# Block 1's probabilities go through VectorE squares and quadrant DMAs instead of TensorE transposes

## The edit

`BY_PE` goes from 2 to 1, so only block 0 is transposed by TensorE. In iteration 0 VectorE transposes block 1's four probability tiles into squares in slots 5 (two tiles), 6 and 7, and SyncE issues the 16 moves when all four are done. ScalarE makes the high parts of the six chunks in slots 11 to 13 (before: 7 to 9), GpSimd makes the low parts there (before: VectorE, in slots 7 to 9), and TensorE multiplies with the values in slots 12 to 15 (before: 8 to 10).

```diff
--- before.py
+++ after.py
@@ -58,7 +58,7 @@
 BLOCK_SLOT = {2 * t + 3: t for t in range(SUB)}
 
 
-BY_PE = 2
+BY_PE = 1
 SQ = 32
 QUADS = P // SQ
 MOVES = QUADS * QUADS
@@ -66,8 +66,9 @@
 
 FIRST_SCORE = {0: 0, 1: 1, 3: 2, 4: 3}
 FIRST_EXP = {1: 0, 2: 1, 4: 2, 5: 3}
-FIRST_TRANSPOSE = {7 + i: (2 * i, 2 * i + 1) for i in range(KC // 2)}
-FIRST_VALUE = {8 + i: (2 * i, 2 * i + 1) for i in range(KC // 2)}
+FIRST_BLOCK = {5: (0, 1), 6: (2,), 7: (3,)}
+FIRST_SPLIT = {11 + i: (2 * i, 2 * i + 1) for i in range(KC // 2)}
+FIRST_VALUE = {12: (0,), 13: (1, 2), 14: (3, 4), 15: (5,)}
 NEXT_SCORE = {9 + 2 * t: t for t in range(SUB - 1)}
 NEXT_EXP = {10 + 2 * t: t for t in range(SUB - 1)}
 NEXT_NORMALISE = {11 + 2 * t: t for t in range(SUB - 1)}
@@ -167,7 +168,6 @@
         attn = ctx.enter_context(nc.psum_tensor("attn", [P, 2 * TB], F32))
         scores = attn[:, 0:KEYS]
         x_sum = attn[:, 0:TB]
-        probsT = attn[:, TB:2 * TB]
 
 
 
@@ -189,7 +189,7 @@
 
         def probsT_of(a, k):
 
-            return first_probsT[k] if a == 0 else (probsT, sum2)[k % 2]
+            return first_probsT[k]
 
         def score_buffers(a):
 
@@ -267,7 +267,7 @@
             def move_squares(a):
 
                 sp.wait_ge(squares_ready, SUB * (a - BY_PE + 1))
-                sp.wait_ge(pT_split, KC * a)
+                sp.wait_ge(pT_split, KC * (a + 1) - KC)
                 if isinstance(a, int) and a == BY_PE:
                     sp.wait_ge(w1i_split, QUARTERS)
                     sp.wait_ge(w2i_split, 1)
@@ -279,6 +279,7 @@
             def iteration(j, do):
                 if do.first:
                     load_queries(2)
+                    move_squares(1)
                 if do.split_q:
                     load_queries(j + 3)
                 if do.mlp2_end:
@@ -324,8 +325,7 @@
 
             def iteration(j, do):
                 for s in range(FC):
-                    if do.values and not do.first and s in SPLIT_SLOT:
-                        k = SPLIT_SLOT[s]
+                    for k in FIRST_SPLIT.get(s, ()) if do.first else (SPLIT_SLOT[s],) if do.values and s in SPLIT_SLOT else ():
                         pool.wait_ge(pT_hi_done, KC * (j + 1) + k + 1)
                         nc.gpsimd.tensor_tensor(by_quad(pT_lo[k]), pT_raw[k], by_quad(pT_hi[k]).bitcast(F32),
                                                 ALU.subtract).then_inc(pT_split, 1)
@@ -435,7 +435,7 @@
                     if do.first:
                         if s in FIRST_EXP:
                             exponentials(1, FIRST_EXP[s])
-                        for k in FIRST_TRANSPOSE.get(s, ()):
+                        for k in FIRST_SPLIT.get(s, ()):
                             transposed_hi(1, k)
                         if s == NEXT_Q_SLOT:
                             split_queries(2)
@@ -588,8 +588,8 @@
                             normalise(1, FIRST_EXP[s])
                         if s in FIRST_SCORE:
                             row_max(1, FIRST_SCORE[s])
-                        for k in FIRST_TRANSPOSE.get(s, ()):
-                            transposed_lo(1, k)
+                        for t in FIRST_BLOCK.get(s, ()):
+                            transpose_squares(1, t)
                         if s in NEXT_EXP:
                             guard_sum(2, NEXT_EXP[s])
                             invert_sum(2, NEXT_EXP[s])
@@ -647,9 +647,9 @@
             def score(a, t):
                 if t == 0:
                     pe.wait_ge(q_split, a + 1)
-                if t == 0 and isinstance(a, int) and BY_PE <= a <= BY_PE + 1:
+                if t == 0 and isinstance(a, int) and 2 <= a <= 3:
                     pe.wait_ge(exp_done, SUB * a)
-                elif t >= score_buffers(a) and not (isinstance(a, int) and a == BY_PE and t == SUB - 1):
+                elif t >= score_buffers(a) and not (isinstance(a, int) and a == 2 and t == SUB - 1):
                     pe.wait_ge(exp_done, SUB * a + t - score_buffers(a) + 1)
                 ts = slice(t * P, (t + 1) * P)
                 for lo, hi in ((0, TB), (TB, KEYS)):
@@ -660,8 +660,6 @@
             def transpose(a, k):
                 if k == 0:
                     pe.wait_ge(probs_ready, SUB * (a + 1))
-                elif a == 1 and k >= 2:
-                    pe.wait_ge(pT_split, KC * a + k - 1)
                 for t in range(SUB):
                     last = nc.tensor.transpose(probsT_of(a, k)[:, t * P:(t + 1) * P],
                                                probs[t][:, k * P:(k + 1) * P], ident[:])
@@ -752,7 +750,7 @@
                     if s == 0:
                         pe.wait_ge(x2_hi_done, j)
                     if isinstance(j, int) and n == 0:
-                        pe.wait_ge(exp_done, SUB * (BY_PE + 1) - 1)
+                        pe.wait_ge(exp_done, SUB * 3 - 1)
                     banks = h2_banks(do)
                     back = HBANKS if s < HBANKS else len(banks)
                     if not (isinstance(j, int) and n < back):
@@ -803,9 +801,6 @@
                         values(j + 1, VALUE_SLOT[s], j + 3 if do.attend else NB)
                     if do.mlp1 and s >= LAG1:
                         mlp1_out(s - LAG1)
-                    if do.first:
-                        for k in FIRST_TRANSPOSE.get(s, ()):
-                            transpose(1, k)
                     if do.mlp2 and do.mlp2_end and s in late_slot:
                         mlp2_out(j - 2, late_slot[s])
                     if do.mlp2 and s >= lag2:
```

## What the kernel has to compute

```python
kv_pool = kv.reshape(B, H // 4, 4, W // 4, 4, C).mean(axis=(2, 4))   # 768 keys
kv_flat = kv_pool.reshape(B, -1, C) @ w_sr                           # k = v
s = (q @ k.T) / sqrt(C)                                              # 12288 x 768, C = 128
a = exp(s - s.max(-1)); a /= a.sum(-1) + 1e-9
x = a @ v
h = x @ w_in                                                         # 128 x 2048
x = maximum(0.01 * h, h) @ w_out                                     # 2048 x 128
h = x @ w2_in
g = where(h >= 1, h, where(h <= -1, 0, (h + 1) ** 2 / 4))
out = g @ w2_out
```

## Baseline

| | |
|---|---|
| median of three runs | 1341.33 us |
| the profiled execution's span | 1338.9 us |
| TensorE busy | 1310.7 us, 98% |
| VectorE busy | 1057.5 us, 79% |
| ScalarE busy | 944.5 us, 71% |
| GpSimd busy | 789.9 us, 59% |
| chain that ended last | PE 95%, DVE 2%, SPq 1% |

### One profiled run, no edit

The page is one execution under the profiler, slowest core; times in us unless marked ns, Lnnn a source line. Parts: engine busy times, 40 slices in busy tenths (PEclk is TensorE's granted clock), DMA queues, the critical chain, the costliest instruction groups (busy, mean ns, idle before and its releaser), DMA issues.

```text
span 1338.9 us, 20349 instructions
## 1 busy us (share of the span) xinstructions
PE 1310.7 (98%) x5792; PEld 1065.6 (80%) x5792; DVE 1057.5 (79%) x1620; ACT 944.5 (71%) x1691; POOL 789.9 (59%) x556
## 2 busy tenths in 40 slices
PE   5989999999999999999999999999999999999998
PEld 4768888888888888888888888888888888888886
DVE  6678878778788787787887878878778788787776
ACT  2567768678677686786776867767768677676666
POOL 2616376574673765746747657467476574674646
PEclk9999999999999999999999999999999999999999
DMA  9002220211202202112022021120220201202000
GB/s 363 17 3 55 61 56 8 63 32 31 63 0 63 55 8 63 29 33 63 0 63 55 8 63 26 36 63 0 63 55 8 63 23 39 52 4 55 2 7 16
DMA packets 26424, 59.11 MB, mean 44 GB/s; under 512 B 6688, under 2 KB 6816, under 8 KB 25760
## 3 DMA queue, kind: packets, MB, share of 16 engines
q1 hardware_dynamic: 26400, 58.81, 15.9%
HBM read 17.89 MB, written 6.29 MB: 18 GB/s over the span
## 4 chain that ended last, share of the span: by engine, by line
PE 95%; DVE 2%; SPq 1%; DMA 1%; ACT 1%; issue 0%; POOL 0%; POOLq 0%; ACTq 0%
PE sums L645 13%; PE sums L641 13%; PE sums L642 13%; PE hidden L641 13%; PE hidden L645 13%; PE hidden L642 13%; PE attn L641 5%; PE attn L645 5%; PE attn L642 5%; SPq L276 1%; DVE probs L522 1%; DMA stages<-kvT 1%; DVE probs L534 0%; DVE neg_max L477 0%; ACT probs L355 0%
## 5 line engine op out<-in xcount | busy, mean ns | idle before, releaser
L335 POOL TENSOR_TENSOR g_lo<-stages,g_hi 128x512 fp32r<-128x512 f32 x384 | 526.2, 1371 | 511.3 <-ACT g_hi L405 509.0
L581 DVE SCALAR_TENSOR_TENSOR g_lo<-hidden,g_hi 128x512 fp32r<-128x512 f32 x384 | 261.6, 681 | 180.4 <-ACT g_hi L419 178.6
L419 ACT ACTIVATE g_hi<-hidden 128x512 fp32r<-128x512 f32 x384 | 230.1, 599 | 234.1 <-PE hidden L645 227.0
L556 DVE SCALAR_TENSOR_TENSOR stages<-stages 128x512 f32<-128x512 f32 x368 | 295.7, 803 | 22.1 <-ACT stages L433 20.5
L573 DVE TENSOR_TENSOR stages<-hidden,stages 128x512 f32<-128x512 f32 x384 | 265.2, 691 | 12.7
L433 ACT ACTIVATE stages<-hidden 128x512 f32<-128x512 f32 x368 | 221.3, 601 | 68.8 <-PE hidden L645 41.0
L405 ACT ACTIVATE g_hi<-stages 128x512 fp32r<-128x512 f32 x384 | 241.8, 630 | 22.6 <-DVE stages L573 22.4
L330 POOL TENSOR_TENSOR pT_lo<-stages,pT_hi 128x512 fp32r<-128x512 f32 x132 | 216.8, 1642 | 0.0
L641 PE MATMUL hidden<-x_hi,w1i_lo 128*128 128x512 f32 x384 | 152.2, 396 | 0.8 <-ACT x_hi L373 0.8
L645 PE MATMUL sums<-g_lo,w2o_hi 128*128 128x512 f32 x384 | 151.9, 395 | 0.8 <-POOL g_lo L335 0.7
L641 PE MATMUL sums<-g_hi,w2o_lo 128*128 128x512 f32 x384 | 151.5, 395 | 1.1 <-ACT stages L413 1.1
(11 more groups left out here) (112 smaller groups left out, 2051.9 us busy)
## 6 DMA issues: line engine op xcount, KB each, us to landing
stages<-stages SPq DMA_DIRECT2D x352, 96.0 KB, 2.1
q_raw<-qT SPq DMA_DIRECT2D x24, 256.0 KB, 2.6
stages<-kvT SPq DMA_DIRECT2D x12, 512.0 KB, 8.8
outT<-stages SPq DMA_DIRECT2D x24, 256.0 KB, 2.0
stages<-w_out SPq DMA_DIRECT2D x2, 1024.0 KB, 14.1
stages<-w_in SPq DMA_DIRECT2D x2, 1024.0 KB, 14.0
stages<-w_inT SPq DMA_DIRECT2D x1, 1024.0 KB, 13.9
probs<-w_sr SPq DMA_DIRECT2D x1, 64.0 KB, 1.8
```

Source lines behind the costliest of these rows:

```text
L335: nc.gpsimd.tensor_tensor(g2_lo[s % RING][:], g2[s % RING], g2_hi[s % RING][:].bitcast(F32), ALU.subtract).then_inc(g2_split, 1)
L419: nc.scalar.activation(g1_hi[s % RING][:], h1[s % HBANKS], ACT.Relu).then_inc(g1_hi_done, 1)
L556: nc.vector.scalar_tensor_tensor(g2[s % RING], g2[s % RING], 1.0, g2[s % RING], ALU.min, ALU.mult).then_inc(bent_done, 1)
L581: nc.vector.scalar_tensor_tensor(g1_lo[s % RING][:], h1[s % HBANKS], 0.0, g1_hi[s % RING][:].bitcast(F32), ALU.max, ALU.subtract).then_inc ...
```

## Expected

TensorE was taken to bound the whole span, but to wait for others in iteration 0, where the change acts. An end 5 to 6 us later plus 1.6 us of half clock led to 1348 us, range 1344.5 to 1351.5 us.

## Timing with the edit

Slower: a run takes 0.57% more time than it did.

The changed kernel takes 1348.81 us (median of 5 runs, 1348.63 to 1349.93) against 1341.33 us before (also a median of 5 runs here). The ratio is 1.0057, with a 95% interval of 1.0046 to 1.0068: it is slower by 7.5 us. The profiled execution has a span of 1348.1 us; it is the slowest of the five (1349.93 us).

A forecast was written before the change was run, and what follows sets the result against it.

The forecast's parts named there:

- The landing: Iteration 0, block 1: squares complete near 61.4 us, plus 11.7 us for sixteen issues and a landing, high parts at 73.1 us.
- The idle time in slot 12: Iteration 0: TensorE reaches slot 12's product with the values near 67.5 us and idles about 6 us.
- most of the 1.75 us comes back: Iteration 0: TensorE's removed 1.75 us wait for the last normalised tile mostly returns as a wait for VectorE's low parts.
- the 2.4 us of transposes: Iteration 0: 24 small transposes leave TensorE, three groups of about 0.8 us; with the 1.75 us wait, some 4 us at most.
- The half clock behind the wait: Behind slot 12's wait: granted clock 0.50, as the earlier kernel's 3.3 us after a 2.9 us wait, probably costing 1.6 us again.
- The end of iteration 0: TensorE ends at 86 to 87 us against 81.1 us, 5 to 6 us more, before the half clock's cost.
- the sum: Iteration 0: high parts at 73.1 us, TensorE resuming from 74.3 us, some 11.5 us of work, ending at 86 to 87 us.
- The work behind the wait: After slot 12's wait: sixteen products of 0.70 us and a 1.05 us score tile less what is started, some 11.5 us.
- The rest of the kernel: Iteration 1 and the rest do the same work in the same order and give nothing back.
- strongest case to the contrary: Iteration 0: longer other waits bring TensorE to slot 12 no earlier than the moves land; only 24 transposes count, 1339 us.
- The last normalise: Iteration 0, VectorE: it ends at 56.6 us, taken from the profile before, and the path of squares and moves starts there.

## Looking back

### Why the prediction was right, and where its steps were off

**The main cause** of the 7.5 us is the latency of the quadrant moves. Before the change TensorE transposed block 1's probabilities between its own products. Now the products with the values in slot 12 of iteration 0 wait for a serial path: the last normalise (end 56.9 us), four squares with two low parts between them (61.6 us), sixteen DMA issues of about 0.63 us each and a landing of 2.2 us (74.2 us), then ScalarE's high part and GpSimd's low part. With block 1's moves left out, and the squares and slot 8's wait kept, the kernel took 1342.84 us instead of 1348.81 us; against 1341.63 us for the kernel before, timed beside it, a loss is not resolved.

**The landing.** The prediction put the squares' end at 61.4 us and the first high part at 73.1 us. They were at 61.6 and 74.2 us, of which 0.3 us are this execution's later start. The path was right; the train of sixteen issues was 11.0 us, not 10.1 us, because one issue took 1.50 us where the others took 0.6 us.

**The idle time in slot 12.** It was predicted as 6 us, with TensorE at slot 12 near 67.5 us. It was 3.7 us, plus 0.6 us for GpSimd's low part, as TensorE came near 71.2 us. The step that failed is that "most of the 1.75 us comes back" in slot 8. That wait became 4.1 us, because two of the squares stand in front of the low part for which TensorE waits, and 6.0 us at granted clock 0.50 followed it, of which the prediction had nothing. With 15 matmuls filling slot 8 that half clock was gone and TensorE came to slot 12 2.7 us earlier, so it is most of the miss. It cost nothing: the wait in slot 12 grew from 3.7 to 6.3 us instead, and the landing stayed where it was. By the same reasoning, and not tested by itself, the 2.4 us of transposes that were saved went into the wait too.

**The half clock behind the wait.** The prediction took 1.6 us from a stretch of 3.3 us at granted clock 0.50 behind this wait of the kernel before:

```profile
90.08 0.50 PE L641 MATMUL attn<-kT_hi,q_lo 128*128 128x512 f32 x1 [2.88 <-POOL q_lo L303]
```

In the first trace of the changed kernel the stretch lasted 6.0 us; in a second execution of the same kernel about 3 us. With matmuls filling slot 12, the way from first high part to last product was 13.7 us, against 15.8 and 14.3 us in the two traces. The term is 0.6 to 2.1 us and varies with the execution, and a 0.5 us wait for ScalarE, which appears only at the full clock, takes part of it back. That 1.6 us lies inside is partly luck, as the prediction assumed one length. The timed runs do not resolve the term: with slot 12 alone filled the kernel took 1349.32 us, with both waits filled 1347.31 us against 1349.55 us for the changed kernel beside it, with overlapping intervals. The Trainium skill ("TensorE: Matmul & The Clock Gate", section "What's actually happening") says that a clock gate sets the array's clock to half or full speed by how busy the engine has recently been. By that rule both waits bring a drop and a filled one does not, and the traces agree: granted clock 0.50 behind both waits, and 1.00 there in the kernel with both filled.

**The end of iteration 0.** By the sum it was 5 to 6 us later, and 1.6 us for the clock, so 6.6 to 7.6 us. The two profiled executions, before and after, are 9.3 us apart there; counted from the same instruction ahead of the stage they are 9.1 us apart, and the second trace of the changed kernel has 7.2 us. The work behind the wait was undersized: from the first high part to the end of the last product the sum has 12.9 to 13.9 us (73.1 to 86 or 87 us), and at the full clock it takes 14.1 us, the wait for GpSimd's first low part and the one for ScalarE's exponential among them.

**The rest of the kernel.** That it gives nothing back was right: from the start of iteration 0's last product to the end there are 1258.1 us after against 1258.2 us before. The total of 1348 us came close, 0.8 us under the median, because the sum starts from the landing and its terms missed by little: counted from the same instruction the landing was 0.8 us too early, the work 0.2 to 1.2 us too short, and the clock's 1.6 us inside what was measured. The idle time, taken 2.3 us too long, does not enter the sum. The prediction's strongest case to the contrary, in which TensorE reaches slot 12 no earlier than the moves land, did not come: even with its half clock TensorE was there 3.7 us before it could go on.

**The last normalise.** It took 2.55 us on VectorE beside GpSimd's 5.0 us subtraction of a weight, and 0.62 us for the tile before it:

```profile
51.42 0.62 DVE L534 TENSOR_SCALAR probs<-probs,inv_sum 128x768 f32<-128x768 f32 x1
51.49 5.00 POOL L312 TENSOR_TENSOR w2i_lo<-stages,w2i_hi 128x2048 fp32r<-128x2048 f32 x1
```

With it on ScalarE the landing came 3.0 us earlier and the time fell by 2.2 us (1346.65 us). The prediction had this start from the kernel before, and it is part of why the path began as late as 56.9 us. The Trainium skill ("SBUF — State Buffer", section "SBUF: two separate sides") describes a port pair that VectorE and GpSimd share: a VectorE instruction in a two-port mode or a GpSimd instruction locks it for its whole length, and the other waits. The trace agrees for this operation: it ended at 56.9 us, 0.4 us after GpSimd's subtraction (51.49 + 5.00). The squares' transposes, some of them beside GpSimd's work too, kept 0.93 to 0.98 us throughout the kernel.

### What to carry to other kernels

Taking work off the engine that bounds a kernel helps only if the substitute's latency fits between producer and consumer. Here 2.4 us of transposes were exchanged for 12.6 us of serial issues and landing inside one iteration. Later blocks have the room: in the trace of the kernel before, block 3's last square ended at 132.4 us and its first high part began at 164.7 us. Before moving work, write down when the last input is ready, add the train of issues and not only one landing, and compare with the time at which the first consumer gets there. And when a stage has two waits in a row, fill or shorten the first and look whether the second grows by as much: if so, the first is off the path and the second's releaser counts.

### What was not expected of the hardware

Block 1's train of 16 issues, each of 96 KB, from SyncE's queue took 10.4, 10.6, 10.7, 10.8, 11.0 and 11.5 us in six executions. In each of them one of the first five issues took longer, 0.82 to 1.92 us, where the others took about 0.6 us; why is open. The lower clock behind slot 12's wait lasted 6.0 us in one execution and about 3 us in another of the same kernel, behind waits of 3.7 and 3.5 us; behind slot 8's wait of 4.1 us it lasted 6.0 us in the changed kernel and 3.4 us in the kernel without block 1's moves.
